# In-place quadrant differences of the down projection in another order, and a weight load moved past the turn of the layers

## The edit

The four in-place combinations of the down phase are chained another way. Before, `D -= B`, `B -= A` (which reads the old A) and `A += D` were made one after another behind each of the four splits of product 3, and `C -= A` behind those of product 7. Now `B = D - B` and `A += B` are made behind the splits of product 3, `D -= A` behind those of product 6, and `C -= A` as before. D-B thus lies where B was and B-A (as D-A', where A' is the new A) where D was, so products 5 and 7 read swapped places (`D_ROLE`), and the places of `G` are given to the quadrants of the next block in mirrored order instead of rotated. At the turn of the layers the load of weight chunk 3 leaves the tail of the first `down` and stands at slot 7 of the second `up`, and VectorE's part of the summed weights of chunk 0 (`low_S(2, 0)`) comes one unit sooner, ahead of `low_2`.

```diff
@@ -29,6 +29,7 @@
 
 A_, B_, C_, D_ = range(4)
 ROLE = {1: A_, 2: C_, 3: D_, 4: C_, 5: B_, 6: A_, 7: D_}
+D_ROLE = {1: A_, 2: C_, 3: D_, 4: C_, 5: D_, 6: A_, 7: B_}
 T_OF = {7: 0, 5: 1, 6: 2, 4: 3}
 
 NB = 4
@@ -271,7 +272,7 @@
             return T_BASE["U", m] + 4 * b + kind + 1
 
         def t_count_d(m, b, kind, u):
-            return T_BASE["D", m] + 16 * b + (12 + u if kind == 3 else 3 * u + kind) + 1
+            return T_BASE["D", m] + 16 * b + {0: 2 * u, 2: 2 * u + 1, 1: 8 + u, 3: 12 + u}[kind] + 1
 
         def bent_count(m, J, blk):
             return g_index(m, J, blk) + 1 if m == 0 else 4 * NJ + J + 1
@@ -315,8 +316,11 @@
 
         G_PLACE = (1, 3, 0, 2)
 
+        def g_place(b, role):
+            return G_PLACE[(role if b % 2 == 0 else 3 - role)]
+
         def g_block(b, role, u):
-            return G[:, G_PLACE[(role + b) % 4], 2 * u:2 * u + 2, :]
+            return G[:, g_place(b, role), 2 * u:2 * u + 2, :]
 
         def y_block(blk):
             return (0 if blk in (11, 21) else 1), (0 if blk in (11, 12) else 2)
@@ -412,7 +416,7 @@
 
             def load_g(m, b, role, u):
                 sp.dma_start(g_block(b, role, u), g_dram[m, b, role, 2 * u:2 * u + 2].rearrange(
-                    "c p t -> p c t")).then_inc(g_loaded[(role + b) % 4][u], 16)
+                    "c p t -> p c t")).then_inc(g_loaded[g_place(b, role)][u], 16)
 
             def g_in_dram(m, b):
                 for i in range(4):
@@ -831,8 +835,8 @@
                 if op in T_OF:
                     act.wait_ge(t_made, t_count_d(m, b, T_OF[op], u))
                 else:
-                    act.wait_ge(g_loaded[(ROLE[op] + b) % 4][u], 16 * (NB * m + b + 1))
-                nc.scalar.copy(o_hi[:, n % RING], g_block(b, ROLE[op], u)).then_inc(o_hi_ready, 1)
+                    act.wait_ge(g_loaded[g_place(b, D_ROLE[op])][u], 16 * (NB * m + b + 1))
+                nc.scalar.copy(o_hi[:, n % RING], g_block(b, D_ROLE[op], u)).then_inc(o_hi_ready, 1)
 
             def snap1(m, J):
                 act.wait_ge(u_done, u_count(m, J, 1))
@@ -920,6 +924,8 @@
                         high_S(2 * m + 1, next_chunk(s, 11))
                     if m == 1 and s == 4:
                         high_S(2, 1)
+                    if m == 1 and s == 7:
+                        load_raw(act, 2, 3)
                     c = own_chunk(m, s, 2)
                     if c is not None and c + 2 < CH:
                         load_raw(act, 2, c + 2)
@@ -959,7 +965,6 @@
                             high_S(2, 0)
                         if n - ND == 5:
                             load_raw(act, 2, 2)
-                            load_raw(act, 2, 3)
 
             FIRST_HIGH = {3: 0, 4: 1, 6: 2, 7: 3, 8: 4, 9: 5, 10: 6, 11: 7}
             act.wait_ge(half_set, 1)
@@ -1070,20 +1075,21 @@
             def low_d(m, n):
                 b, op, u = UNITS[n]
                 dve.wait_ge(o_hi_ready, o_count_d(m, n))
-                nc.vector.tensor_tensor(o_lo[:, n % RING], g_block(b, ROLE[op], u), o_hi[:, n % RING].bitcast(F32),
+                nc.vector.tensor_tensor(o_lo[:, n % RING], g_block(b, D_ROLE[op], u), o_hi[:, n % RING].bitcast(F32),
                                         ALU.subtract).then_inc(o_ready, 1)
 
             def make_td(m, b, kind, u):
 
                 a, bb, c, d = (g_block(b, role, u) for role in (A_, B_, C_, D_))
                 if kind == 0:
-                    dve.wait_ge(g_loaded[(B_ + b) % 4][u], 16 * (NB * m + b + 1))
-                    nc.vector.tensor_tensor(d, d, bb, ALU.subtract).then_inc(t_made, 1)
-                elif kind == 1:
-                    nc.vector.tensor_tensor(bb, bb, a, ALU.subtract).then_inc(t_made, 1)
+                    dve.wait_ge(g_loaded[g_place(b, B_)][u], 16 * (NB * m + b + 1))
+                    nc.vector.tensor_tensor(bb, d, bb, ALU.subtract).then_inc(t_made, 1)
                 elif kind == 2:
                     dve.wait_ge(t_made, t_count_d(m, b, 0, u))
-                    nc.vector.tensor_tensor(a, a, d, ALU.add).then_inc(t_made, 1)
+                    nc.vector.tensor_tensor(a, a, bb, ALU.add).then_inc(t_made, 1)
+                elif kind == 1:
+                    dve.wait_ge(t_made, t_count_d(m, b, 2, u))
+                    nc.vector.tensor_tensor(d, d, a, ALU.subtract).then_inc(t_made, 1)
                 else:
                     dve.wait_ge(t_made, t_count_d(m, b, 2, u))
                     nc.vector.tensor_tensor(c, c, a, ALU.subtract).then_inc(t_made, 1)
@@ -1206,8 +1212,9 @@
                         b, op, u = UNITS[n]
                         if op == 3:
                             make_td(m, b, 0, u)
+                            make_td(m, b, 2, u)
+                        elif op == 6:
                             make_td(m, b, 1, u)
-                            make_td(m, b, 2, u)
                         elif op == 7:
                             make_td(m, b, 3, u)
                     elif m == 0 and n - ND < RING:
@@ -1223,10 +1230,9 @@
                         if i in (1, 2):
                             low_01(2, i - 1)
                         if i == 3:
+                            low_S(2, 0)
                             low_2(2, 0)
                             low_2(2, 1)
-                        if i == 4:
-                            low_S(2, 0)
 
             FIRST_LOW = {4: 0, 5: 1, 7: 2, 8: 3, 9: 4, 10: 5, 11: 6}
             nc.vector.memset(w_lo[:, CH - 1, 0:3, :].bitcast(F32), 0.0).then_inc(warm_zeroed, 1)
```

## The computation

```python
attn_out = _attn_ref(**attn_kwargs)          # chunked attention, 4 x 8 heads x 768 x 64
x = attn_out.transpose(0, 2, 1, 3).reshape(B * S, H * D)      # 3072 x 512
x = _moe_ref(x=x, **moe_kwargs)
return _moe2_ref(x=x, **moe2_kwargs)

def _moe_ref(x, w_in, w_out):                # w_in 512 x 2048, w_out 2048 x 512
    h = x @ w_in
    relu6 = np.clip(h + 3.0, 0.0, 6.0)
    g = h * relu6 / 6.0
    return (g @ w_out).astype(np.float32)

def _moe2_ref(x, w_in, w_out):
    h = x @ w_in
    g = np.maximum(0.01 * h, h)
    return (g @ w_out).astype(np.float32)
```

## The kernel as it stood

| | |
|---|---|
| Median of 3 runs | 1080.63 us (1076.28 to 1080.84) |
| Profiled execution | 1080.31 us, span 1078.5 us, granted clock 0.995 |
| TensorE matmuls busy | 1058.6 us (98%) |
| VectorE busy | 836.5 us (78%) |
| ScalarE busy | 526.0 us (49%) |
| GpSimd busy | 113.9 us (11%) |
| Chain that ended last | PE 88%, DVE 6%, DMA 3%, issue 1%, ACT 1% |

### One profiled run, no edit

How to read it: one execution, slowest core, us unless ns; L and a number is a source line. 1 busy time by engine, 2 the same in 40 slices (tenths; PEclk the granted TensorE clock), 3 DMA queues, 4 the chain that set the end, 5 groups by cost and what they waited for, 6 DMA issues and landing times.

```text
span 1078.5 us, 18846 instructions
## 1 busy us (share of the span) xinstructions
PE 1058.6 (98%) x7196; PEld 1029.8 (95%) x7196; DVE 836.5 (78%) x1269; ACT 526.0 (49%) x863; POOL 113.9 (11%) x134
## 2 busy tenths in 40 slices
PE   8899999999999989999999899999999999999998
PEld 6798999999999989999999899999999999999998
DVE  6667899797698995958587799485798987768593
ACT  3454566565576744444444455242455544444441
POOL 0001312000024400000000341000124100000000
PEclk9899999999999999999999999999999999999999
DMA  8667656445358645261612453424468352525301
GB/s 207 190 194 208 198 167 196 151 141 172 98 181 278 203 140 198 84 208 40 198 73 74 174 178 126 160 103 161 149 213 276 128 191 89 205 88 194 100 30 44
DMA packets 91785, 167.41 MB, mean 155 GB/s; under 512 B 8656, under 2 KB 74192, under 8 KB 91184
## 3 DMA queue, kind: packets, MB, share of 16 engines
q1 hardware_dynamic: 87088, 149.42, 42.5%
q10 hardware_dynamic: 4608, 16.78, 4.8%
HBM read 103.25 MB, written 62.91 MB: 154 GB/s over the span
## 4 chain that ended last, share of the span: by engine, by line
PE 88%; DVE 6%; DMA 3%; issue 1%; ACT 1%; POOL 0%; SPq 0%; ACTq 0%; DVEq 0%; POOLq 0%
PE ps L714 40%; PE ps L647 35%; PE ps L602 6%; PE ps L556 3%; PE ps L579 2%; PE ps L568 2%; DMA w_raw<-in_w_up 1%; DMA first_qk<-in_qk_t 1%; DVE o L1073 1%; DVE g L1111 1%; DMA w_raw<-in_w_down 1%; DVE s L1104 1%; DVE o L1067 0%; DVE w_lo L1042 0%; DVE d L1176 0%
## 5 line engine op out<-in xcount | busy, mean ns | idle before, releaser
L714 PE MATMUL ps<-o,w_hi 128*128 128x384 f32 x1792 | 454.9, 334 | 4.0 <-issue 2.3
L647 PE MATMUL ps<-o,w_hi 128*128 128x384 f32 x1568 | 403.0, 338 | 3.3 <-ACT s L841 2.9
L714 PEld LDWEIGHTS ps<-o,w_hi 128*128 128x128 f32 x1792 | 323.2, 188 | 5.5 <-issue 2.9
L714 PE MATMUL ps<-o,w_lo 128*128 128x384 f32 x896 | 299.3, 334 | 0.0
L835 ACT CAST o<-G 128x768 fp32r<-128x768 f32 x224 | 186.2, 837 | 217.5 <-PE ps L714 174.1
L647 PEld LDWEIGHTS ps<-o,w_hi 128*128 128x128 f32 x1568 | 282.1, 188 | 8.1 <-issue 4.6
L1073 DVE TENSOR_TENSOR o<-G,o 128x768 fp32r<-128x768 f32 x224 | 213.7, 969 | 98.0 <-ACT o L835 97.9
L647 PE MATMUL ps<-o,w_lo 128*128 128x384 f32 x784 | 263.0, 335 | 0.0
L714 PEld LDWEIGHTS ps<-o,w_lo 128*128 128x128 f32 x896 | 168.2, 188 | 0.0
L647 PEld LDWEIGHTS ps<-o,w_lo 128*128 128x128 f32 x784 | 147.7, 188 | 0.0
L1104 DVE TENSOR_TENSOR s<-s,ps 128x384 f32<-128x384 f32 x168 | 90.7, 550 | 58.1 <-PE ps L647 57.5
(11 more groups left out here) (70 smaller groups left out, 1032.3 us busy)
## 6 DMA issues: line engine op xcount, KB each, us to landing
g_dram<-g SPq DMA_DIRECT2D x256, 192.0 KB, 2.1
G<-g_dram SPq DMA_DIRECT2D x128, 384.0 KB, 4.6
qk<-in_qk_t SPq DMA_DIRECT2D x42, 330.0 KB
w_raw<-in_w_up ACTq DMA_DIRECT2D x16, 512.0 KB, 4.3
w_raw<-in_w_down ACTq DMA_DIRECT2D x16, 512.0 KB, 5.1
v_win<-in_v_w SPq DMA_DIRECT2D x42, 192.0 KB, 4.2
x<-d SPq DMA_DIRECT2D x16, 384.0 KB, 2.3
x<-x SPq DMA_DIRECT2D x4, 1536.0 KB, 6.8
```

Of the source, the lines that this page charges most:

```text
L647: last = nc.tensor.matmul(ps[:, u_bank(J, op), 0:TH], wt, ot, start=(n == 0 and op in (1, 2, 5)), stop=(n == 5), skip_group_check=True)
L714: last = nc.tensor.matmul(ps[:, banks.start + e, 0:TH], wt, ot, start=(fresh and c == 0 and i == 0), stop=(c == CH - 1 and i == 2), skip_g ...
```

## A guess before measuring

TensorE was taken to bound the kernel, busy 98% of the span; 2.9 + 2.9 + 1.1 = 6.9 us off 1080.6 gave 1073.7 us, taken as 1073.9 for small remainders, range 1070.5 to 1077.5 us.

## Timing with the edit

Run time went down by 0.88%.

The changed kernel took 1068.3 us (1066.69 to 1072.4, five runs) against 1078.78 us (1076.28 to 1080.84, five runs) for the kernel before: a ratio of 0.9912, 95% interval 0.9895 to 0.993, or 9.5 us less (7.5 to 11.3); the two medians lie 10.5 us apart.

The account below looks back on a forecast made before the run.

Parts of the forecast that it names:

- only TensorE's idle time can be given back: Whole kernel: TensorE's matmuls, busy 98% of the span, all stay; only 6.9 us of its idle time can go.
- the sum: 2.9 us at the turn of the layers, plus product 3 stalls of 2.9 and 1.1 us: 6.9 us off 1080.6.
- the copy of line 841 waited only for a weight load in front of it: Turn of the layers: ScalarE's copy sits behind the load of chunk 3; moving the load removes the whole 2.9 us wait.
- VectorE's work at product 3 starves TensorE and one operation fewer cures it: First block of each down: four operations take 3.5 us, TensorE's unit 2.1 us; one fewer per unit gives -4.0 us.
- the 1.1 us of the forecast: Second layer's down, first block: the stalls at product 3 that the forecast expected to go.
- a chained operation waits 0.1 us: Down phase, VectorE: each chained addition waits some 0.1 us for its predecessor, leaving about 3.1 of 3.5 us saved.
- the earlier split of the summed weights helps the next links along: Turn of the layers: a unit sooner, it starts GpSimd about a microsecond earlier, so the next links move along with TensorE.
- a late load might collide with the reload of x: Second up: chunk 3's load meets the 1.5 MB reload, lands 3 to 4 us late and stalls it; about 1078 us.
- the range: Whole time: 1070.5 to 1077.5 us around the predicted 1073.9 us.
- the 6.9 us: Whole kernel: the total gain forecast, from TensorE's idle time at the turn and at product 3 in both layers.

Follow-up runs that it names:

- the late split: The changed kernel with the split of the summed weights of chunk 0 put back one unit later, behind low_2: 1070.68 us against 1078.97 us, ratio 0.9932.

## Review

### Why the direction was right and the size was not

**The cause of the outcome.** The change made the kernel 9.5 us faster (7.5 to 11.3) mainly because it took nearly all of TensorE's idle time behind the attention phase away, and with it a stretch of low clock. Between the first matmul of the first down and the end, the trace has 8.6 us less (716.8 to 708.2 us). The four terms, each from the traces of before and after: the stalls at product 3 in the first down, 2.9 to 0.4 us; the second down as a whole, 232.7 to 231.0 us, 1.1 us of it a stall; the wait at the turn of the layers, 2.9 us to none there, with a new one of 0.4 us some 15 us later; and 1.6 us of low clock behind that wait. That is 2.5 + 1.7 + 2.5 + 1.6 = 8.3 us of the 8.6.

**That only TensorE's idle time can be given back: right for the waits, and the failing step of the sum.** The forecast added up the idle times, 2.9 us at the turn among them, and put the clock behind them at nothing: it took all matmuls for equally fast. Behind the 2.88 us of idle time the granted clock fell to 0.51 (1.2 instead of 2.4 GHz) and 18 matmuls took 4.78 us. When 16 stand-in matmuls filled the same gap of the kernel before, the clock stayed at 1.00 and the 18 took 3.20 us. So the wait cost 4.5 us, not 2.9 us. The edits at the turn alone gave 3.9 us of that back up to the end of the second up, and 3.6 us up to the end of the kernel, since a new wait of 0.4 us and a stall of 0.3 us came in. The price of the clock could have been read ahead: the kernel before also waits 2.7 us up to 43.4 us, and behind it the granted clock from 45 to 49 us is 0.59:

```profile
PE ps L579 <- ACT probs_T L755: 2.7, 1, 2.7
```

```profile
45.00:49.00 4.00, 4.00 (x18) 0.59 0.82 235
```

The Trainium skill's page "TensorE: Matmul & The Clock Gate", section "HAM oscillation — how this bites in real kernels", describes this: a wait of the PE lowers the clock again, and the work behind it starts cold. The traces here agree in kind, with 0.50 to 0.69 behind waits of 2.5 and 2.9 us; the waits in the page's example are longer, about 3 to 5 us, so here shorter ones were enough.

**That the copy of line 841 waited only for a weight load in front of it: right.** With the load alone put back into the changed kernel, TensorE again waited 2.5 us for that copy, the clock fell to 0.50, and the stretch from the first down to the end grew from 708.2 to 711.9 us. The moved load and the earlier split of the summed weights alone, put into the kernel before, gave 3.2 us (1.9 to 4.6) in whole time.

**That VectorE's work at product 3 starves TensorE and one operation fewer cures it: right, with sizes off both ways.** With the subtraction moved back to product 3 and all else of the change kept, the stalls were 3.9 us in the first down and 2.0 us in the second, and the stretch from the first down to the end 714.6 us instead of 708.2 us. The new order alone, without the edits at the turn, shortened it by 4.5 us. In the first down the cure left 0.4 us where the forecast left none. In the second it gave more than the 1.1 us of the forecast: 1.7 us between the two traces, and the old order loses 1.1, 1.4 or 2.2 us there from trace to trace, of which the forecast took the one value that its trace had. The guess that a chained operation waits 0.1 us was right (0.98 us from start to start in the kernel after, 0.87 us for an unchained one); that this costs TensorE little holds only with the subtraction moved away, since with it at product 3 the stalls of the first down were 1.0 us longer than in the kernel before.

**That the earlier split of the summed weights helps the next links along: right, but small.** It started GpSimd 1.6 us sooner, measured against the last matmul of the first down, where the forecast had about one. With it alone undone TensorE waited 1.0 us for a copy behind the next weights, and the stretch from the first down to the end was 0.5 us longer. The clock stayed at 1.00.

**That a late load might collide with the reload of x: it did not happen.** The load of chunk 3 went out at 599.81 us and the reload at 602.91 us. This load and the next landed 4.1 to 4.3 us after they went out, the first by about 604 us, and GpSimd began on that chunk at 608.48 us, held back by VectorE's split of the chunk before and not by a transfer.

**That the time fell below the range, and not only beyond the 6.9 us: the base and the attention phase, in which the change has no part.** This much of the gain is luck. The forecast was taken off 1080.63 us, the median of three runs; five runs gave 1078.78 us, and 1.9 us of the miss in microseconds is that base. The 8.6 us of the traces, taken off 1080.63 us, would have given 1072.0 us, inside the range. The trace of after also reaches the first down 3.4 us sooner, in a phase that the change does not touch. Both traces run the same 3146 matmuls there with waits of 8.7 and 8.6 us, but from 20 to 60 us the granted clock is 0.91 before and 1.00 after. The five timed executions of the changed kernel show the same: 1066.69 us with a granted clock of 1.000, 1072.4 us with 0.996. With the summed weights split later, which costs 0.5 us from the first down to the end, six executions gave 7.3 us less than the kernel before (5.4 to 9.4), against 9.5 us from the five of the changed kernel.

**The rest stays open.** The moment of the first down's first matmul spreads over 3.4 us in eight traces, and both the clock and the waits ahead of it differ from trace to trace; what decides that was not tried. Between 8.6 us in the traces and 9.5 us in the whole times lies 0.9 us, well inside the interval. The edits at the turn alone and the new order alone gave 3.2 and 3.3 us in whole time (each 1.9 to about 4.7) but 3.6 and 4.5 us between the first down and the end, so whole times can't show how they add. Filling the gap at the turn with matmuls gave nothing in whole time (ratio 1.0002, 0.9988 to 1.0017): what the clock gave, a longer stall in the second down took in the trace, and it is not known whether the one brings the other.

### What to carry to other kernels

Price a wait of the engine that bounds the kernel with what follows it: look at the granted clock and the matmul count in the few microseconds behind the gap, not only at its length. Where a gain is larger than forecast, compare the granted clock of the phases that the change leaves alone before calling it the change's. An instruction stream that issues a transfer also waits for that transfer's buffer, so a load placed for the next stage can hold back a short copy on which everything stands; move the load behind the copy. Where a helper engine feeds a ring, count its operations per unit at the densest product, and spread them over the products where it has slack.

### What the runs showed of the hardware that was not expected

A wait of 2.53 us was enough for the granted clock to fall to 0.50 behind it, while after waits of 0.97 to 1.40 us behind the attention phase (the product 3 stalls, the late split) it stayed at 1.00. The length of a wait alone does not decide it. In the attention phase of the kernel before the clock was 0.50 from 28 to 30 us behind a wait of 1.3 us that ended at 26.4 us, and it stayed at 1.00 there behind waits of 1.3 us in the traces with the gap filled and with the load put back.

GpSimd and VectorE slow each other in places where both work. In the kernel after VectorE's splits of 128x768 took 0.94 to 0.96 us wherever GpSimd did no addition; of the eight that ran wholly beside additions seven took 1.49 or 1.50 us. At the turn GpSimd's addition of 128x256 took 0.79 us at 594.15 and 1.45 us at 595.78, beside two splits of VectorE that took 1.49 us instead of 0.95 us:

```profile
595.15 1.49 DVE L1072 TENSOR_TENSOR o<-t,o 128x768 fp32r<-128x768 f32 x1
596.56 1.49 DVE L1072 TENSOR_TENSOR o<-x,o 128x768 fp32r<-128x768 f32 x1
```

```profile
594.15 0.79 POOL L542 TENSOR_TENSOR w_sum<-w_raw 128x256 f32<-128x256 f32 x1 [218.07 <-DVE w_lo L1047]
...
595.78 1.45 POOL L545 TENSOR_TENSOR w_sum<-w_sum,w_raw 128x256 f32<-128x256 f32 x1
```

No experiment kept the two apart, so that one slows the other is read from this overlap alone. So GpSimd's earlier start did not bring its sums forward by as much: it started 1.6 us sooner against the last matmul of the first down than before, yet its four sums took 4.49 us (594.15 to 598.64) instead of 3.66 us (602.00 to 605.66).
